# Reordering ScalarE, TensorE and GpSimd work beside attention in a fused attention, expert and gated-layer kernel

### What does this kernel compute?

```python
# q, k, v: 4 x 8 heads x 576 x 64
scores = q @ k.T / 8
kth = 32nd largest score of each row
attn = softmax(where(scores >= kth, scores, -1e9))
x = (attn @ v) as 2304 x 512
# experts: tokens with x @ w_skip > 0, top 1 of 8, 512 -> 1024 -> 512
y = p_top * (relu(x @ w1[e]) @ w2[e]);  x = x + y
# gated layer, 512 -> 1536 -> 512
g = x @ w_gate
out = (g * sigmoid(g) * (x @ w_val)) @ w_out
```

### What was edited?

On ScalarE, the copy of the attention output opens each window, the expert's ReLU or output copy of the window before comes next (it stood in the later part of that window), and the stores of an expert's output are issued late in the window. On TensorE, the products that form the remainders of the weights (chunk 0) are done in two windows of every three, one PSUM bank each, one product ahead of the turn of the probabilities and one behind it; before, all four stood behind the value product in one window of three. ScalarE's copy of them is divided in the same way. On GpSimd, the remainders of the gated activations stand ahead of the scatter. The first two late expert tiles are written out ahead of the loop on SyncE, ScalarE and TensorE.

```diff
+        def late_tiles(eng, count, one):
+            with eng.If(count > 0):
+                one(NE // 2, 0)
+                with eng.If(count > 1):
+                    one(NE // 2, 1)
+                    with eng.If(count > 2):
+                        with eng.Fori(NE // 2 + 1, MT // 2) as jj:
+                            for par in range(2):
+                                with eng.If(2 * jj + par < count + NE):
+                                    one(jj, par)
...
 # GpSimd, beside
+                if m:
+                    for k in splits_at(m - 1, w - 1):
+                        alo(m - 1, k)
                 if w == W_PLACE:
                     scatter(m, range(0, 2))
                 if w == W_PLACE + 1:
                     scatter(m, range(2, NT))
-                if m:
-                    for k in splits_at(m - 1, w - 1):
-                        alo(m - 1, k)
...
 # ScalarE
-            def split_rest(s):
-                par = s % 2
-                act.wait_ge(split_left, s + 1)
-                nc.scalar.activation(wl[par][:, 0, :, :].rearrange("p c f -> p (c f)"), pA[:, :], ACT.Copy)
-                nc.scalar.activation(wl[par][:, 1, :, :].rearrange("p c f -> p (c f)"), pB[:, :], ACT.Copy).then_inc(split_lo, 1)
+            def split_rest(s, g):
+                act.wait_ge(split_left, 2 * s + g + 1)
+                copy = nc.scalar.activation(wl[s % 2][:, g, :, :].rearrange("p c f -> p (c f)"), (pA, pB)[g][:, :], ACT.Copy)
+                if g:
+                    copy.then_inc(split_lo, 1)
...
                 nc.scalar.activation(ysb[par][:, :], pC[:, 0:DM // 2], ACT.Copy).then_inc(q["e_yc"], 1)
+
+            def store_y(m, j, par):
+                q = sems[m]
                 act.wait_ge(q["e_yc"], j + 1)
                 for g in range(2):
                     act.dma_start(ys[...], ysb[...]).then_inc(q["e_ys"][par], 16)
...
 # ScalarE, beside
-                if W_EXP <= w < W_LATE:
-                    j, second = (w - W_EXP) // 2, (w - W_EXP) % 2
-                    if second:
-                        keep_y(m, j, j // 2, j % 2)
-                        if j % 2 and j + 1 < NE:
-                            copy_tokens(m, j // 2 + 1)
-                    else:
-                        relu(m, j)
+                if W_EXP < w <= W_LATE and (w - 1 - W_EXP) % 2:
+                    j = (w - 1 - W_EXP) // 2
+                    store_y(m, j, j % 2)
...
+            def expert_of(c, w):
+                m = c - 1
+                if W_EXP <= w < W_LATE:
+                    j, second = (w - W_EXP) // 2, (w - W_EXP) % 2
+                    if second:
+                        keep_y(m, j, j // 2, j % 2)
+                        if j % 2 and j + 1 < NE:
+                            copy_tokens(m, j // 2 + 1)
+                    else:
+                        relu(m, j)
...
 # ScalarE, main loop
+                    if n:
+                        copy_out(n - 1)
+                    if c:
+                        expert_of(c, w - 1)
                     if g < HEADS and n % VT and (n - 1) % VT % MID == 3:
                         q_upper(g)
-                    if n:
-                        copy_out(n - 1)
                     if n + 4 < N:
                         copy_scores(n + 4)
                     copy_probsT(n)
...
-                        if w % 3 == 2:
-                            split_rest(w // 3)
+                        if w % 3:
+                            split_rest(w // 3, w % 3 - 1)
...
 # TensorE
-            def split_diff(s):
-                par = s % 2
-                pe.wait_ge(raw_in[par], (s // 2 + 1) * 32)
-                pe.wait_ge(split_hi, s + 1)
-                wait(pe, split_lo, s)
-                for g, bank in enumerate((pA, pB)):
+            def split_diff(s, g, minus):
+                par, bank = s % 2, (pA, pB)[g]
+                if minus:
+                    nc.tensor.matmul(bank[:, :], cs[:, C_NEG:C_NEG + P], wh[par][...].bitcast(F32),
+                                     start=False, stop=True).then_inc(split_left, 1)
+                else:
+                    pe.wait_ge(raw_in[par], (s // 2 + 1) * 32)
+                    pe.wait_ge(split_hi, s + 1)
+                    wait(pe, split_lo, s)
                     nc.tensor.matmul(bank[:, :], ident, wr[par][...], start=True, stop=False)
-                    last = nc.tensor.matmul(bank[:, :], cs[:, C_NEG:C_NEG + P], wh[par][...].bitcast(F32),
-                                            start=False, stop=True)
-                last.then_inc(split_left, 1)
...
 # TensorE, main loop
                     if c:
                         beside(c, w, 0)
+                    elif w % 3:
+                        split_diff(w // 3, w % 3 - 1, False)
                     turn_probs(n)
                     if c:
                         beside(c, w, 1)
+                    elif w % 3:
+                        split_diff(w // 3, w % 3 - 1, True)
                     attend(n)
                     if c:
                         after(c, w)
-                    elif w % 3 == 1:
-                        split_diff(w // 3)
```

More of the change, by code:

```diff
@@ L410, in late_experts, with one @@
                 count = late_count(sp, m)
[L411 to L424, removed]
+                def one(jj, par):
+                    j = 2 * jj + par
+                    e = sp.value_load(tabs[m][0:1, ds(j - NE, 1)], min_val=0, max_val=NE - 1)
+                    sp.wait_ge(q["e_T"], j - NE + PAIRS - 1)
+                    sp.dma_start(xt[par][0:XS, :], xs[ds(j * XS, XS), :]).then_inc(q["e_xt"][par], 16)
+                    sp.wait_ge(q["e_h"], 2 * j)
+                    for r in range(2):
+                        sp.dma_start(half(late_first[r]), first_half(w1e[ds(e, 1)].rearrange("e p c f -> p (e c) f"), r)).then_inc(q["l_w1"], 16)
+                    for r in range(2):
+                        sp.wait_ge(q["e_y"], 2 * j - 1 + r)
+                        sp.dma_start(half(late_second[r]), second_half(w2e[ds(e, 1)].rearrange("e p c f -> p (e c) f"), r)).then_inc(q["l_w2"], 16)
+                late_tiles(sp, count, one)
             def gv(m, fc):
@@ L745, in late_experts, with one @@
                 count = late_count(act, m)
[L746 to L751, removed]
-                                relu(m, j)
-                                keep_y(m, j, jj, par)
+                def one(jj, par):
+                    j = 2 * jj + par
+                    copy_late_tokens(m, j)
+                    relu(m, j)
+                    keep_y(m, j, jj, par)
+                    store_y(m, j, par)
+                late_tiles(act, count, one)
             def x_hi(m, t):
@@ L1255, in late_experts, with one @@
                 count = late_count(pe, m)
[L1256 to L1267, removed]
+                def one(jj, par):
+                    j = 2 * jj + par
+                    turn_late_tokens(m, j, jj, par)
+                    pe.wait_ge(q["l_w1"], (j - NE) * 32 + 32)
+                    for r in range(2):
+                        hidden(m, j, r, half(late_first[r]), j - NE + PAIRS + 1, 0)
+                    pe.wait_ge(q["l_w2"], (j - NE) * 32 + 32)
+                    for r in range(2):
+                        from_hidden(m, j, r, half(late_second[r]))
+                late_tiles(pe, count, one)
             def turn_x(m, t):
@@ L1309, in down @@
                     last.then_inc(o_ready, 1)
-            def split_diff(s):
-                par = s % 2
-                pe.wait_ge(raw_in[par], (s // 2 + 1) * 32)
-                pe.wait_ge(split_hi, s + 1)
-                wait(pe, split_lo, s)
-                for g, bank in enumerate((pA, pB)):
+            def split_diff(s, g, minus):
+                par, bank = s % 2, (pA, pB)[g]
+                if minus:
+                    nc.tensor.matmul(bank[:, :], cs[:, C_NEG:C_NEG + P], wh[par][:, g, :, :].rearrange("p c f -> p (c f)").bitcast(F32),
+                                     start=False, stop=True).then_inc(split_left, 1)
[3 more added lines that the diff above has]
+                    wait(pe, split_lo, s)
                     nc.tensor.matmul(bank[:, :], ident, wr[par][:, g, :, :].rearrange("p c f -> p (c f)"), start=True, stop=False)
-                    last = nc.tensor.matmul(bank[:, :], cs[:, C_NEG:C_NEG + P], wh[par][:, g, :, :].rearrange("p c f -> p (c f)").bitcast(F32),
-                                            start=False, stop=True)
-                last.then_inc(split_left, 1)
             def beside(c, w, part):
```

### What did one profiled run look like?

The page is one execution under the profiler, slowest core; times in us unless marked ns, Lnnn a source line. Parts: engine busy times, 40 slices in busy tenths (PEclk is TensorE's granted clock), DMA queues, the critical chain, the costliest instruction groups (busy, mean ns, idle before and its releaser), DMA issues.

```text
span 1332.6 us, 32512 instructions
## 1 busy us (share of the span) xinstructions
PE 1168.2 (88%) x13156; PEld 993.1 (75%) x13156; DVE 879.7 (66%) x1851; ACT 565.0 (42%) x1152; POOL 667.3 (50%) x455
## 2 busy tenths in 40 slices
PE   5777778699889997999799997999899998879998
PEld 4555556587779985878679985877789987659987
DVE  8899898986797679777387779766688430012210
ACT  4657566465453344544353344554542221111112
POOL 5776766777673337565573337756762130010013
PEclk9789788799989989999899999999999999999989
DMA  3643346499744352998534443899234378954410
GB/s 118 240 143 124 114 152 228 154 377 389 255 136 156 128 184 98 324 341 311 191 124 156 147 161 120 308 334 323 91 112 153 133 274 303 390 187 169 176 52 32
DMA packets 127198, 263.46 MB, mean 198 GB/s; under 512 B 8823, under 2 KB 25591, under 8 KB 126784
## 3 DMA queue, kind: packets, MB, share of 16 engines
q1 hardware_dynamic: 118240, 245.42, 52.1%
q0 software_dynamic: 3520, 11.52, 2.5%
q10 hardware_dynamic: 5280, 4.33, 1.0%
HBM read 233.33 MB, written 31.07 MB: 198 GB/s over the span
## 4 chain that ended last, share of the span: by engine, by line
PE 60%; POOL 11%; issue 9%; DMA 8%; ACT 6%; DVE 5%; ACTq 1%; SPq 1%; POOLq 0%; DVEq 0%
PE pA L1227 6%; PE pC L1239 6%; PE psTU L1164 4%; PE psTU L1148 3%; POOL sc L571 3%; POOL ex L573 3%; PE psS L1139 3%; DMA rq<-in_qx 3%; DMA e<-in_w 2%; PE pC L1290 2%; PE pD L1290 2%; PE pC L1291 2%; PE pD L1291 2%; PE pC L1292 2%; PE pD L1292 2%
## 5 line engine op out<-in xcount | busy, mean ns | idle before, releaser
L571 POOL TENSOR_SCALAR sc<-sc,m 128x576 f32<-128x576 f32 x144 | 249.3, 1731 | 223.4 <-DVE m L910 153.7
L910 DVE MAX8 m<-wk 128x8 f32<-128x576 f32 x432 | 310.2, 745 | 0.1
L919 DVE MATCH_REPLACE8 wk<-m,wk 128x576 f32<-128x576 f32 x288 | 213.9, 743 | 0.0
L573 POOL TENSOR_TENSOR ex<-sc,ex 128x576 f32<-128x576 f32 x144 | 204.8, 1422 | 12.0
L910 DVE MAX8 m<-sc 128x8 f32<-128x576 f32 x144 | 108.7, 755 | 99.1 <-ACT sc L654 98.6
L603 POOL TENSOR_TENSOR al<-a,ah 128x512 fp32r<-128x512 f32 x48 | 62.6, 1306 | 212.1 <-ACT ah L774 212.0
L1148 PE MATMUL psTU<-cs,ex 128*128 128x128 f32 x720 | 118.4, 290 | 50.6 <-POOL ex L573 32.2
L654 ACT ACTIVATE sc<-psS 128x576 f32<-128x576 f32 x144 | 93.6, 650 | 155.0 <-PE psS L1140 99.6
L665 ACT ACTIVATE pT<-psTU 128x640 f32<-128x640 f32 x144 | 101.7, 706 | 105.5 <-PE psTU L1148 104.4
L1148 PEld LDWEIGHTS psTU<-cs,ex 128*128 128x128 f32 x720 | 91.5, 148 | 69.7 <-POOL ex L573 39.6
L1164 PE MATMUL psTU<-vb,pT 128*64 128x65 f32 x2560 | 107.3, 233 | 35.1 <-ACT pT L665 33.4
(11 more groups left out here) (167 smaller groups left out, 2525.7 us busy)
## 6 DMA issues: line engine op xcount, KB each, us to landing
e<-in_w SPq DMA_DIRECT2D x120, 1024.0 KB, 9.0
wh<-wh_scratch SPq DMA_DIRECT2D x48, 512.0 KB, 3.6
wl<-wl_scratch SPq DMA_DIRECT2D x48, 512.0 KB, 4.5
more<-in_w SPq DMA_DIRECT2D x12, 1024.0 KB, 14.7
rq<-in_qx SPq DMA_DIRECT2D x32, 320.0 KB
rk<-in_kx SPq DMA_DIRECT2D x32, 288.0 KB, 4.7
wh_scratch<-wh SPq DMA_DIRECT2D x12, 512.0 KB, 2.7
wl_scratch<-wl SPq DMA_DIRECT2D x12, 512.0 KB, 4.2
```

Source lines behind the costliest of these rows:

```text
L571: nc.gpsimd.tensor_scalar(sc[n % SB][:, :], sc[n % SB][:, :], m8[n % SB][:, TOPK - 1:TOPK], None, ALU.is_ge).then_inc(mask_ready, 1)
L573: nc.gpsimd.tensor_tensor(ex[n % 2][:, 0:S], sc[n % SB][:, :], ex[n % 2][:, 0:S], ALU.mult).then_inc(probs_ready, 1)
L910: nc.vector.max(m8[n % SB][:, 8 * r:8 * r + 8], (wk[n % 2] if r else sc[n % SB])[:, :]).then_inc(done, 1)
L919: nc.vector.match_replace(out=wk[n % 2][:, :], in_to_replace=m8[n % SB][:, 8 * r:8 * r + 8], in_values=(wk[n % 2] if r else sc[n % SB])[:, ...
```

### How long did it take before?

| | before |
|---|---|
| median of 3 runs | 1331.71 us |
| the profiled execution | 1334.44 us, span 1332.6 us |
| TensorE matmuls busy | 1168.2 us (88%) |
| TensorE weight loads busy | 993.1 us (75%) |
| VectorE busy | 879.7 us (66%) |
| ScalarE busy | 565.0 us (42%) |
| GpSimd busy | 667.3 us (50%) |
| chain that ended last | PE 60%, POOL 11%, issue 9%, DMA 8%, ACT 6%, DVE 5% |

### What was expected?

VectorE was taken to limit the first 36 attention windows, TensorE the expert windows. Terms of 6 + 8 + 5 + 3 = 22 us, counted at two thirds, 15 us, gave 1317 us, range 1303 to 1328.

### What happened to the run time?

Run time went down by 1.1%.

The changed kernel took 1318.77 us (median of 4 runs, 1308.35 to 1321.41) against 1331.11 us (4 runs, 1328.47 to 1332.12): a ratio of 0.9889, 95% interval 0.9848 to 0.9931. The kernel before was timed again beside each group of experiments, so its median differs between them. The profiled execution took 1321.41 us.

A forecast was written before the change was run, and what follows sets the result against it.

The forecast's parts named there:

- The first term: First 36 attention windows: remainder products split over windows, around the turn, recover about half of 13.6 us VectorE waits, 6 us.
- The mechanism forecast: First attention windows: one tile's pair per window, one product before the turn, one while ScalarE copies turned probabilities; 6 us.
- The terms for the expert windows: Expert windows: output copy first 8 us, GpSimd's remainders ahead of the scatter 5 us, earlier query load 3 us.
- The third term: Expert windows: output keeping and high parts ahead of the ReLU let SyncE start the next query load earlier; 3 us.
- The rival: Before the turn TensorE stalls behind ScalarE's rounding, 2 us in each of twelve rounds, reaching VectorE; 1340 us; slower: chance 0.07.

### Why was the prediction right in sum and wrong in its parts?

**The main cause is the place of the weight-remainder products on TensorE, in the first 200 us.** Behind the value product they hold up the next scores, for which VectorE waits, the engine that limits this stretch. The prediction gave 1317 us (1303 to 1328) and faster; 1318.77 us was measured. With those products alone moved, the kernel took 1317.52 us, 0.9842 of before (0.9801 to 0.9883), and the copy of the first logits came at 212.4 us where it was 225.7. With those products alone put back, everything else changed, it took 1333.38 us, 0.9974 (0.9952 to 0.9995), with the logits at 225.6 us.

**The first term took half of a row that came back whole: 6 us forecast, 14.3 us measured.** It was got from the waits booked as VectorE waiting for ScalarE's score copy, 13.6 us in that stretch, of which I took half, with no reason from the trace. The halving is the step that failed: the term had the right row and the wrong size. From 15 to 202 us those waits came to 11.8 us, and VectorE was busy 175.00 of the 187 us, so they were all but 0.2 us of its idle time there:

```profile
DVE m L910 <- ACT sc L654: 11.8, 5, 4.8
```

In the changed kernel VectorE was busy 186.73 us, and no wait of it for a score copy is left between 15 and 202 us. Nothing took their place.

**The mechanism forecast was half right.** I expected dividing the products over two windows to help, and the copy of the turned probabilities to cover one product. Division does nothing: two products behind the value product in each of two windows left the logits at 226.3 us. Four in one window, two on each side of the turn of the probabilities, brought them to 211.7 us, as good as the change. All four ahead of the turn brought 219.4 us. The trace of before shows the block behind the value product of the window at 108.8 us (start, length, engine and line):

```profile
109.50 1.75 PE L1317 MATMUL pA<-wr,cs 128*128 128x512 f32 x2
...
111.04 1.92 PE L1318 MATMUL pA<-wh,cs 128*128 128x512 f32 x2
...
112.75 1.29 PE L1317 MATMUL pB<-wr,cs 128*128 128x512 f32 x2
...
113.87 1.02 PE L1318 MATMUL pB<-wh,cs 128*128 128x512 f32 x2
...
114.33 0.70 PE L1139 MATMUL psS<-kh,qs 128*128 128x288 f32 x1
...
115.47 0.65 ACT L654 ACTIVATE sc<-psS 128x576 f32<-128x576 f32 x1 [4.79 <-PE psS L1140]
...
116.26 0.76 DVE L910 MAX8 m<-sc 128x8 f32<-128x576 f32 x1 [0.98 <-ACT sc L654]
```

From 109.5 to 114.3 us TensorE does nothing for attention. ScalarE's next item is the copy of the scores, so it stands idle for 4.79 us, and the copy of the turned probabilities and the next exponential stand behind that copy. The row maxima that the next exponential needs were ready at 106.31 us, and ScalarE took them up at 116.75 us, after both copies:

```profile
105.56 0.75 DVE L910 MAX8 m<-sc 128x8 f32<-128x576 f32 x1
...
116.02 0.70 ACT L665 ACTIVATE pT<-psTU 128x640 f32<-128x640 f32 x1
...
116.75 0.20 ACT L658 ACTIVATE ngm<-m 128x1 f32<-128x1 f32 x1
```

The Trainium skill, "TensorE: Matmul & The Clock Gate", section "Architectural detail: the array is 16× 32×32, not 1× 128×128", says that ScalarE's and VectorE's queues are strict first in, first out. The trace agrees: nothing of ScalarE ran in those 4.79 us, though these maxima were ready. Around the turn the block is cut: TensorE had to wait there in any case, for the masked probabilities ahead of it and 0.8 us for ScalarE's copy behind it. TensorE's waits for that copy fell from 24.3 us (30 times) to 10.8 us (13 times) between 15 and 202 us. That wait need not be filled for the gain, though: with all four in one window, two on each side, it was still 20.3 us. What fell in both is ScalarE's wait for the scores, from 50.2 us to 2.7 us in the changed kernel and to 6.8 us with all four around the turn. It isn't the only wait that counts, as it was 5.2 us with all four ahead of the turn, where ScalarE waited 43.0 us for the turned probabilities instead. Why short pieces behind the value product give nothing at all is not settled by these runs: ScalarE's score copy still waited 38.9 us there, 50.2 us before.

**The terms for the expert windows, 8 us for the output copy, 5 us for GpSimd's remainders and 3 us for an earlier query load, came to about nothing in sum.** From the first logits to chunk 3's the changed kernel took 0.2 us more than before: chunk 0's experts lost 5.4 us, chunk 1's and the stretch ahead of them gained 4.3 and 1.1 us. With ScalarE's order, GpSimd's order and the late tiles as changed and the products put back, the kernel took 0.9974 of before. The waits that the prediction named went away, but they were not what set the length of these stretches. GpSimd's remainders ahead of the scatter removed TensorE's 10.4 us of waits, yet the stretch from chunk 2's logits to ScalarE's copy of its first tokens took 32.3 us before and 32.2 us after. VectorE was all but full there too, 31.14 and 31.00 us busy:

```profile
799.00:831.30 32.30, 25.17 (x200) 19.73 (x199) 31.14 (x76) 13.75 (x29) 24.08 (x19) 0.89 0.37 131
```
```profile
784.80:817.00 32.20, 25.19 (x200) 20.16 (x200) 31.00 (x73) 13.87 (x29) 24.13 (x19) 0.83 0.37 130
```

The output copy ahead of the expert's copy and stores gave about 1 us for each pair of experts (79.1 to 76.8, 81.5 to 78.0 and 86.6 to 83.4 us over three pairs of each chunk). In two of the chunks it was paid back behind them: from the last tokens to the first gather, 27.0 us became 34.4 us in chunk 0 and 33.3 us became 37.1 us in chunk 2, while chunk 1 kept its 47 us. I scaled the sum by two thirds for such losses; the right factor for these terms was near zero. That the forecast of 1317 us came out was luck: one term was more than twice as large as forecast, and the others cancelled.

**What the new order costs in chunk 0 repeats.** The three kernels with ScalarE's new order (the changed one, the one with the products put back, the one with the last expert's store issued at once) took 154.4 to 155.1 us for chunk 0's expert stretch, the five without it 149.1 to 151.0 us; in chunk 1 it is the reverse, 172.1 to 173.6 against 175.8 to 179.5 us, and in chunk 2 there is no difference, 169.4 to 171.6 against 169.2 to 171.7 us. All three also have GpSimd's new order and the written-out late tiles, and no run separates these from ScalarE's order. Chunk 0's experts run against the weight loads. DMA issues from 285 to 330 us, changed kernel (KB each, median us to landing):

```profile
e<-in_w SPq DMA_DIRECT2D x13, 1024.0 KB, 12.3
rq<-in_qx SPq DMA_DIRECT2D x2, 320.0 KB, 11.3
rk<-in_kx SPq DMA_DIRECT2D x2, 288.0 KB, 12.1
```

Keys land in 4.1 us as the median of the whole run, and here in 12.1 us, behind expert weights issued by the same engine at 389 GB/s. The Trainium skill, "DMA: Bandwidth & Descriptors", section "Queues, rings and completion order", says that each DMA engine takes a ring's descriptors in ring order; the landing times fit that. In the kernel before they landed in 10.9 us between 300 and 345 us, so the changed order did not make them late. ScalarE's list reaches the keys first. The changed kernel there:

```profile
335.53 0.68 ACT L701 ACTIVATE kh<-rk 128x576 fp32r<-128x576 f32 x1 [3.29 <-DMA rk<-in_kx]
336.38 0.74 ACT L693 ACTIVATE qs<-rq 128x640 fp32r<-128x640 f32 x1 [0.17 <-DMA rq<-in_qx]
336.41 1.34 ACTq L757 DMA_DIRECT2D ys_scratch<-ysb  x2
...
337.80 0.23 ACT L688 ACTIVATE xu<-psTU 128x65 f32<-128x65 f32 x1 [0.68 <-issue]
...
338.08 0.47 PE L1173 MATMUL psTU<-cs,ex 128*128 128x128 f32 x1 [1.91 <-ACT xu L688]
338.16 0.60 ACT L745 ACTIVATE hT<-pA 128x512 f32<-128x512 f32 x1
```

The same window with the products alone moved and ScalarE's order as before:

```profile
337.46 0.68 ACT L689 ACTIVATE kh<-rk 128x576 fp32r<-128x576 f32 x1 [2.40 <-DMA rk<-in_kx]
338.09 0.74 ACT L681 ACTIVATE qs<-rq 128x640 fp32r<-128x640 f32 x1
338.74 0.58 ACT L733 ACTIVATE hT<-pA 128x512 f32<-128x512 f32 x1
...
339.49 0.33 PE L1148 MATMUL psTU<-cs,ex 128*128 128x128 f32 x1 [0.51 <-ACT xu L676]
```

After the keys, the postponed store (1.34 us of issue) and the output copy now stand ahead of the expert's ReLU, which starts 2.63 us behind the keys' copy instead of 1.28, and TensorE stood still 1.91 us instead of 0.51. This can account for a part of the 4 to 5 us. How much the late last store adds stays open: with that store issued at once the stretch still took 154.4 us.

**The third term's 3 us, a query load that starts earlier, shows in chunk 1 and not in the sum.** The chain of the kernel before held 9.63 us of such a load in chunk 1's expert stretch, issued 125.2 us behind that chunk's logits. In the changed kernel the same load was issued 119.0 us behind them, no load of queries is on the chain of that stretch, and the stretch is 4.3 us shorter:

```profile
607.14 0.43 SPq L365 DMA_DIRECT2D rq<-in_qx  x1
```

That the load made the stretch shorter isn't shown. With all four products ahead of the turn and all else as before, no such load is on the chain either, and the stretch took 179.5 us, 177.9 us before. In chunk 0 the chain still holds one, from 324.24 us on:

```profile
324.24 12.06 DMA rq<-in_qx
```

**The rival's stalls were there, and didn't reach VectorE.** TensorE stalling behind ScalarE's rounding ahead of the turn was to cost 2 us in each of twelve rounds. The trace books one such wait to the rounding, and seven more to "issue":

```profile
PE pA L1345 <- ACT wh L709: 0.5, 1, 0.5
...
PE pA L1345 <- issue: 5.4, 7, 1.6
```

All eight end about 0.1 us behind the end of a rounding, as here, where it ended at 56.06 us:

```profile
55.02 1.04 ACT L709 ACTIVATE wh<-wr 128x1024 fp32r<-128x1024 f32 x1
...
56.16 1.10 PE L1345 MATMUL pA<-wr,cs 128*128 128x512 f32 x2 [1.61 <-issue]
```

So TensorE stalled for 5.9 us in all instead of 24 us, and VectorE was full nonetheless (186.73 of 187 us).

### What carries over to other kernels?

Put side work on TensorE where it has to wait for another engine anyway, on both sides of that wait, and not between two steps that an in-order engine copies out one after the other; dividing it without moving it gave nothing here. Bound a gain by the limiting engine's busy time against the stretch's length (175.00 of 187 us). Where one group of waits makes up all the idle time of that engine, as 11.8 us did here, take it whole; check what limits each stretch before adding up waits of an engine that is not it. A wait that goes away is a gain only where the next wait, here for the masked probabilities or the keys, isn't due at the same time.

### What did the runs show of the hardware?

TensorE's granted clock was 1.00 from 319.3 to 334.5 us in the changed kernel, while it was busy throughout; behind 4.4 us in which it was busy for 2.14 us it was 0.73, between its two levels of 1.2 and 2.4 GHz on average, and the expert's 32 products that follow took 4.94 us where the same 32 took 3.67 us in the kernel with the products alone moved. So a stall of 2 us on ScalarE's copy was followed by 32 products that took 1.3 us longer. The other kernel's clock fell a little later, to 0.78 from 344 to 350 us, so the 1.3 us aren't all a net loss.

```profile
319.30:334.50 15.20, 15.20 (x357) 13.57 (x358) 13.50 (x28) 7.05 (x16) 7.05 (x5) 1.00 1.05 389
334.50:338.90 4.40, 2.14 (x27) 1.57 (x24) 1.24 (x3) 2.39 (x5) 1.70 (x2) 0.91 0.57 201
338.90:343.80 4.90, 4.90 (x38) 3.34 (x40) 4.36 (x10) 1.86 (x4) 4.82 (x4) 0.73 0.00 2
```

The last stretch of the kernel, 800 products behind the turn of chunk 3's rows, took 136.8 us at a mean granted clock of 0.97 and 133.7 us at 0.99, in two kernels whose program is the same there.
